# The last tile of each batch without its k transposes and copies

### What does this kernel compute?

```python
# attention, for each t
S_re = ar * S_re - ai * S_im + k[t] v[t]^T
S_im = ar * S_im + ai * S_re_old
y[t] = q[t] . S_re
# x = y with the heads joined: (4, 768, 384)
u  = x + (relu(x^T @ w_tok1) @ w_tok2)^T
x2 = u + relu(u @ w_ch1) @ w_ch2
xn = (x2 - mean) / sqrt(var + 1e-6) * g_ln
out = x2 + relu(xn @ w2_ch1) @ w2_ch2
```

### What was edited?

For tiles 5, 11, 17 and 23 `turn_k` no longer transposes and `keep_khat` no longer copies. In all, 32 of 192 transposes and 8 of 48 copies go. The waits on `k_turned` and `khat_kept` count with `links(n)`, the number of tiles before n that do not end a batch. The wait for the rows (`wait_rows`) stays.

```diff
             def keep_khat(n, part):
-                act.wait_ge(k_turned, 2 * n + part + 1)
+                if ends_batch(n):
+                    return
+                act.wait_ge(k_turned, 2 * links(n) + part + 1)
                 nc.scalar.activation(khat[:, part * HB * D2:(part + 1) * HB * D2], turned[:, 0:HB * D2], ACT.Copy).then_inc(khat_kept, 1)
...
                 log_eps(4)
-                keep_khat(5, 0)
                 use_turns()
                 abs_of_turns(3)
                 cosine(3)
                 sine(3)
-                keep_khat(5, 1)
                 round_piece(act, 2)
...
             def turn_k(n, part):
                 if part == 0:
                     wait_rows(pe, n)
+                if ends_batch(n):
+                    return
                 if n or part:
-                    pe.wait_ge(khat_kept, 2 * n + part)
+                    pe.wait_ge(khat_kept, 2 * links(n) + part)
                 for g in range(HB):
                     last = nc.tensor.transpose(turned[:, g * D2:(g + 1) * D2], rows_of(n)[:, part * HB + g, P:2 * P], ident[0:D2, 0:D2])
...
                 pe.wait_ge(scores_masked, 2 * n + 2)
-                pe.wait_ge(khat_kept, 2 * n + 2)
+                pe.wait_ge(khat_kept, 2 * links(n) + 2)
...
             def mix_tokens(b):
                 pe.wait_ge(scores_masked, 2 * NT * (b + 1))
-                pe.wait_ge(khat_kept, 2 * NT * (b + 1))
+                pe.wait_ge(khat_kept, 2 * (NT - 1) * (b + 1))
```

### What does the profiler show before the change?

The page is one execution under the profiler, slowest core; times in us unless marked ns, Lnnn a source line. Parts: engine busy times, 40 slices in busy tenths (PEclk is TensorE's granted clock), DMA queues, the critical chain, the costliest instruction groups (busy, mean ns, idle before and its releaser), DMA issues.

```text
span 853.9 us, 16507 instructions
## 1 busy us (share of the span) xinstructions
PE 814.8 (95%) x6906; PEld 795.1 (93%) x6906; DVE 472.8 (55%) x811; ACT 418.9 (49%) x758; POOL 26.4 (3%) x39
## 2 busy tenths in 40 slices
PE   0499999999999999999999999999999999999998
PEld 0398899999999999999999999999999999999998
DVE  6998988777676868677824542543133223312122
ACT  7989988777477766676732422231112111211111
POOL 1011000000010000000000000000000000000000
PEclk9999999999999999999999999999999999999999
DMA  9899765665335545343427100000020001000000
GB/s 356 231 161 209 184 145 94 102 155 112 57 68 127 115 84 125 71 85 67 94 38 249 57 1 1 1 1 28 1 84 1 29 25 60 28 1 28 1 28 29
DMA packets 46701, 71.16 MB, mean 83 GB/s; under 512 B 5024, under 2 KB 38048, under 8 KB 46112
## 3 DMA queue, kind: packets, MB, share of 16 engines
q1 hardware_dynamic: 46624, 70.09, 35.4%
HBM read 42.86 MB, written 8.26 MB: 60 GB/s over the span
## 4 chain that ended last, share of the span: by engine, by line
PE 55%; DMA 1%; DVE 1%; SPq 0%; issue 0%; ACT 0%
PE bank L380 17%; PE bank L382 17%; PE bank L381 17%; PE bank L1783 1%; PE bank L1688 1%; DMA rows<-hats 1%; PE bank L1706 1%; PE bank L1710 0%; PE bank L1676 0%; SPq L539 0%; PE bank L1723 0%; DVE turned_x L1408 0%; PE bank L1856 0%; DVE hats L1250 0%; DVE qk_t L1237 0%
## 5 line engine op out<-in xcount | busy, mean ns | idle before, releaser
L855 ACT ACTIVATE hidden<-bank 128x384 fp32r<-128x384 f32 x192 | 94.1, 490 | 345.3 <-PE bank L382 345.3
L1329 DVE SCALAR_TENSOR_TENSOR hidden<-bank,hidden 128x384 fp32r<-128x384 f32 x192 | 106.2, 553 | 254.2 <-ACT hidden L855 254.2
L380 PE MATMUL bank<-ch,hidden 128*128 128x384 f32 x576 | 192.7, 335 | 0.1
L382 PE MATMUL bank<-ch,hidden 128*128 128x384 f32 x576 | 192.7, 335 | 0.0
L381 PE MATMUL bank<-ch,hidden 128*128 128x384 f32 x576 | 192.4, 334 | 0.0
L380 PEld LDWEIGHTS bank<-ch,hidden 128*128 128x128 f32 x576 | 108.1, 188 | 0.9 <-DVE hidden L1329 0.5
L381 PEld LDWEIGHTS bank<-ch,hidden 128*128 128x128 f32 x576 | 108.1, 188 | 0.0
L382 PEld LDWEIGHTS bank<-ch,hidden 128*128 128x128 f32 x576 | 108.1, 188 | 0.0
L380 PE MATMUL bank<-turned_x,ch 128*128 128x384 f32 x288 | 102.3, 355 | 0.3 <-DVE hidden L1329 0.3
L382 PE MATMUL bank<-turned_x,ch 128*128 128x384 f32 x288 | 96.9, 336 | 0.0
L381 PE MATMUL bank<-turned_x,ch 128*128 128x384 f32 x288 | 96.7, 336 | 0.0
(11 more groups left out here) (182 smaller groups left out, 1429.8 us busy)
## 6 DMA issues: line engine op xcount, KB each, us to landing
rows<-hats SPq DMA_DIRECT2D x120, 128.5 KB, 4.6
a_t<-in_a_rows_dram SPq DMA_DIRECT2D x18, 384.0 KB, 5.5
qk_t<-in_qk_rows_dram SPq DMA_DIRECT2D x18, 384.0 KB, 6.0
v_t<-in_v_cols_dram SPq DMA_DIRECT2D x24, 192.0 KB, 6.0
plain_ch<-in_moe_w_ch_dram SPq DMA_DIRECT2D x6, 768.0 KB, 7.8
out_dram<-x_u SPq DMA_DIRECT2D x24, 192.0 KB, 2.0
x_kept_dram<-x_u SPq DMA_DIRECT2D x18, 192.0 KB, 3.4
x_u<-x_kept_dram SPq DMA_DIRECT2D x18, 192.0 KB, 3.3
```

The costliest lines, as they stand in the source:

```text
L380: nc.tensor.matmul(ps, lhs_h, rhs_h, start=first, stop=False, skip_group_check=True)
L382: return nc.tensor.matmul(ps, lhs_l, rhs_h, start=False, stop=final, skip_group_check=True)
L855: nc.scalar.activation(hid_h[:, m % NHID, :], hid_ps[m % 2][:, 0:HALF], ACT.Relu).then_inc(hidden_rounded, 1)
L1329: nc.vector.scalar_tensor_tensor(out=hid_l[:, m % NHID, :], in0=hid_ps[m % 2][:, 0:HALF], scalar=0.0, in1=hid_h[:, m % NHID, :].bitcast(F3 ...
```

### How long did it take before?

| | |
|---|---|
| median of 3 runs | 855.7 us (854.66 to 858.3) |
| span of the profiled execution, which is its own time | 853.9 us |
| TensorE matmul busy | 814.8 us, 95% |
| VectorE busy | 472.8 us, 55% |
| ScalarE busy | 418.9 us, 49% |
| GpSimd busy | 26.4 us, 3% |

### What did the forecast say?

TensorE was taken to set the pace after the first batch, ScalarE and VectorE being tight at tile 5. Six late sets (2.0 us) plus tile 5 (0.5 us) gave 2.5 us off 855.7, so 853.2 us, range 850.8 to 856.0 us.

### What happened to the run time?

Run time stayed within half a per cent, down by 0.35%.

| | before | after |
|---|---|---|
| median of 20 runs | 855.73 us (854.41 to 858.3) | 853.42 us (852.45 to 857.75) |
| span of the profiled execution | 853.9 us | 851.0 us |
| TensorE matmul busy, instructions | 814.8 us, 6906 | 812.1 us, 6874 |
| ScalarE busy, instructions | 418.9 us, 758 | 415.4 us, 750 |

The ratio is 0.9965, with a 95% interval of 0.9953 to 0.9978, so 1.9 to 4.0 us less (0.0022 and 0.0047 of 855.7); the two medians alone give 0.9973. The removed copies show in ScalarE's busy time (3.5 us less).

A forecast was written before the change was run, and what follows sets the result against it.

The forecast's parts named there:

- The end is set by TensorE's queue behind the first batch: After the first batch TensorE sets the pace, so time taken out of its queue comes off the end.
- A set was put at 0.33 us by the distance between two starts: Tiles 11, 17 and 23: four transposes hold TensorE's queue from 434.75 to 435.08 us; six sets make 2.0 us.
- The eight ScalarE copies were called slack, but for tile 5's first: ScalarE's copies, about 0.5 us each, are otherwise slack because TensorE doesn't wait for them.
- Tile 5 was put at 0.5 us: Tile 5, where ScalarE and VectorE are tight: removed copies and TensorE's two sets together count 0.5 us.
- VectorE gets its cosine 0.4 us sooner: Tile 5: removing a 0.47 us copy ahead of ScalarE's cosine brings VectorE, waiting 1.10 us, forward about 0.4 us.
- The feared way to slower: First batch: reordered ScalarE work gives TensorE three waits of 1.83 us, about 858.7 us; chance of slower 0.03.

The follow-up runs named there:

- The third build of the change: The whole change built once more with only blank lines added, against the kernel before: 855.93 us, ratio 0.9997 (0.9983 to 1.0012).

### Why the forecast of 853.2 us came out right, and which of its terms did not

**The end is set by TensorE's queue behind the first batch: right.** The forecast read no wait of TensorE after 200 us; the trace of the kernel before has one, of 0.3 us, too short to matter. From tile 6 to the end the kernel before took 751.96 us and the one after 750.10 us. Over all fourteen profiles this stretch is 752.0 to 752.2 us wherever the late transposes stood as before (four), and 750.1 to 750.4 us wherever they were removed (eight); the two others are the kernel with each late set issued three times (756.1 us) and one whose weight rounding was also moved (753.7 us, with a wait of 1.71 us and a lower clock behind it). The main cause of the measured 2.3 us is this: 24 transposes of tiles 11, 17 and 23, in six sets, no longer hold TensorE's queue, worth 1.8 to 1.9 us.

**A set was put at 0.33 us by the distance between two starts, 2.0 us for six: right, a tenth too much.** 1.86 / 6 = 0.31 us. Issuing each late set three times cost 4.11 us for twelve more, 0.34 us each. The bar length of 0.49 us would have given 2.9 us. The Trainium skill gives about 275 ns in one kernel's context for a 128x128 bf16 transpose in TensorE's transpose mode (TensorE: Matmul & The Clock Gate, Part 4: PE-mode transpose). The bar of one 96x96 fp32 transpose in the kernel before is 246 ns in the median, near that figure. Four times the page's figure would be 1.1 us, an estimate that misses what a set costs, because the four overlap: they hold the queue for 0.33 us.

**The eight ScalarE copies were called slack, but for tile 5's first: right.** With the copies removed and the transposes kept the kernel took 855.5 us, against 855.5 us before on the same chip; with the transposes removed and the copies kept it took 853.8 us. The copies' 3.5 us of ScalarE time bought nothing that the medians show; only tile 5's are worth something, as follows.

**Tile 5 was put at 0.5 us: wrong in the kernel as changed, it gave nothing that can be seen.** The change for tile 5 alone took 856.0 us against 855.5 us before, which doesn't exclude 0.5 us; in the stretch from tile 4's state sum to tile 6 the kernels before and after take 21.93 and 21.99 us. The step that failed is from "VectorE gets its cosine 0.4 us sooner" to "the end comes 0.5 us sooner". The first half was right: VectorE's wait fell from 1.10 to 0.72 us. The gain was then lost 12 us later, when ScalarE waited 0.58 us for the load of a weight piece of 768 KB, the one called piece 5, which it had found ready before. That load was in SyncE's queue behind six row copies that wait for VectorE. With the load moved ahead of them that stretch fell from 21.99 to 21.53 us, and in the kernel before the same move, with the load of v moved too, left it at 21.91 us; so tile 5's part is worth 0.4 us once the load is out of the way.

All of that 0.4 us comes from ScalarE's copies. With the copies gone, TensorE's transposes kept and the loads where they were, the stretch was 21.53 us as well. So in this pair of profiles TensorE's own two sets in tile 5 not only gave nothing: with them gone too, and the load not moved, the stretch was 0.46 us longer. The load of piece 5 was issued equally long after tile 4's state sum in both (10.78 and 10.76 us), but ScalarE could start on it 6.4 us after the issue with the transposes kept and 6.9 us without them. Why it landed later is open; the loads behind it were issued sooner (the two weight loads took SyncE 1.21 us without the transposes and 2.14 us with them), and no run tests whether that is the cause.

**How the sum still met the median.** 2.5 us were forecast and 2.3 us measured (1.9 to 4.0 by the ratio). The profiles give 1.8 to 1.9 us to the change (1.86 us in the first pair, 1.81 us between the means of the eight and the four). The rest isn't the change's: executions differ by about 1 us in when the first loads land, by 1.4 to 2.7 us in whether TensorE has a wait inside tile 4's state sum, and by another 1.0 us where its clock falls behind that wait. Two more builds of the changed kernel, each in a series of 12 runs, had medians of 854.5 and 855.9 us, beside 855.5 and 855.2 us for the kernel before. So 2.3 us is one draw, and 1.8 to 1.9 us is what the stretches support. That the median came within 0.2 us of the forecast is in part luck: the 0.5 us for tile 5 were not there, and about as much came from how the executions fell.

**The feared way to slower, a few new waits of 1.8 us each in the first batch: not seen in the changed kernel.** TensorE's new wait of 0.64 us for v and the 0.4 us more at tile 6 took back no more than tile 5 had won. The mechanism itself is real: moving the rounding of one weight piece behind the u tiles, together with the earlier v load, made a wait of 1.71 us at tile 6's masks, a lower clock of TensorE behind it (1.5 us more), and a kernel of 856.2 us.

### What carries over to other kernels?

Where an engine's queue sets the end, price the removed instructions by the distance between starts, and check with a kernel that repeats them: here 0.33 us read, 0.31 us gained, 0.34 us when repeated. Where an engine is fed by others, follow the time that it gains to the next load that it needs, and see what that load stands behind in its queue. For an effect of 0.2% cut the traces at two fixed instructions: the stretch repeated within 0.3 us, while the medians of three builds of one program spread over 2.5 us. Where a profile has a stop, read the granted clock behind it too: here it cost another 1.0 us.

### What did the runs show of the hardware that I had not expected?

TensorE stopped for 2.3 to 2.7 us (1.44 us in one kernel) in 7 of the 14 profiles, each time at the same place: behind the 40th of the 48 matmuls of one unbroken group, with nothing to wait for in the program. The profile puts it down to issue. The third build of the change:

```profile
80.59 0.79 PE L1727 MATMUL bank<-v_t,scratch 128*32 128x48 f32 x40
84.09 0.33 PE L1727 MATMUL bank<-v_t,scratch 128*32 128x48 f32 x8 [2.71 <-issue]
```

Three of the seven lost more. Behind stops of 2.54, 2.70 and 2.71 us TensorE's granted clock fell to 0.50, 1.2 instead of 2.4 GHz, for some 3 us between 84 and 90 us, and in two of them a group of five matmuls took 2.48 us instead of 1.40 us. In the four others (1.44, 2.26, 2.26 and 2.74 us) it stayed at 1.00 there, so the length of the stop alone doesn't decide it.

The queue that carries instructions moves one packet there. It is the same one in all fourteen, the fifth of the execution. In the seven profiles without the stop it starts between 76.0 and 77.5 us, 6.2 to 6.3 us after the fourth. In the seven with it, it starts between 79.9 and 81.5 us, 8.8 to 10.0 us after the fourth. The kernel before, 76 to 84 us, and the queue view of its first 2 us:

```profile
q1 hardware_dynamic: 1331, 2.44, 104.7%
q8 instruction: 1, 0.02, 1.4%
```

```profile
q8 instruction: 1, 0.02, 5.4%
```

The third build of the change, 80 to 82 us:

```profile
q8 instruction: 1, 0.02, 3.5%
```

The end of the stop follows the packet. The packet lasts 1.11 or 1.12 us in all seven, and TensorE goes on 1.2 to 1.5 us after its end, though the packet's time in the span varies by 1.6 us between them. The shortest stop, 1.44 us, is the one where the packet starts soonest before it, by 1.0 us; in the six others it starts from 0.2 us before the stop to 0.2 us behind its start.

The data queue fills the 16 DMA engines in this stretch. My reading is that TensorE runs out of instructions when its next block is fetched late; this is argued from the times, the profile doesn't say whose instructions the packet carries, and no run changed the fetch. The Trainium skill says that instructions are streamed in blocks of 16 KiB and that crossing from one to the next is mostly hidden (Runtime: NRT & Kernel Launch, Instruction fetch mechanics). The packet's 0.02 MB fits; if the reading is right, it was hidden in seven of these profiles and cost up to 2.74 us in the seven others.

One row ahead of the stop tells the two kinds apart: TensorE's wait for `rows<-plain_hidden`, between 71 and 74 us into the span, is 0.27 to 0.60 us in the seven profiles without the stop and 0.88 to 1.25 us in the seven with it. So data copies came late too in those executions, before the packet did. What makes an execution late, and whether a build can make it more frequent (one build of the change had a median 2.5 us above another), is open.
